# A two-layer FFN behind recurrent attention: where and by which engines the first layer's weights are split into a high and a low part

**Profiler page.** One profiled execution on the slowest core, in us unless ns is written; L12 is line 12 of the kernel. 1 busy time (PEld: TensorE's weight loads), 2 busy tenths in 40 slices (PEclk: granted clock), 3 DMA queues, 4 the chain that ended last, 5 costly groups with the idle time before them and its releaser, 6 DMA issues.

```text
span 1061.6 us, 23791 instructions
## 1 busy us (share of the span) xinstructions
PE 952.6 (90%) x8864; PEld 769.6 (72%) x8864; DVE 621.8 (59%) x1055; ACT 498.3 (47%) x1397; POOL 262.6 (25%) x174
## 2 busy tenths in 40 slices
PE   0254798789999999999999999999999999999998
PEld 0143576567877877787788888888888888888887
DVE  7996768588687879768863433334343343433432
ACT  1254455565656566565756545544233232332322
POOL 7662545273251533425100002340000000000000
PEclk9999999999999999999999999999999999999999
DMA  6524352434334223432410121231001010010000
GB/s 212 142 60 90 90 139 66 117 70 121 83 92 117 60 84 74 121 76 74 107 26 9 58 82 45 90 119 53 7 1 60 0 59 0 0 59 0 30 1 30
DMA packets 66631, 72.31 MB, mean 68 GB/s; under 512 B 32608, under 2 KB 47328, under 8 KB 65120
## 3 DMA queue, kind: packets, MB, share of 16 engines
q1 hardware_dynamic: 52672, 59.01, 19.9%
q10 hardware_dynamic: 13856, 11.89, 4.0%
HBM read 55.93 MB, written 14.94 MB: 67 GB/s over the span
## 4 chain that ended last, share of the span: by engine, by line
PE 74%; DVE 15%; issue 4%; DMA 4%; ACT 3%; ACTq 0%; DVEq 0%; SPq 0%
PE acc_ps L884 12%; PE h_ps L866 11%; PE h_ps L868 11%; PE h_ps L867 11%; PE acc_ps L886 11%; PE acc_ps L888 11%; DVE rk L492 7%; DVE totals L477 3%; DMA stage<-wt_dram 3%; PE a_ps L799 3%; DVE coef L439 1%; PE y_ps L839 1%; PE y_ps L844 1%; PE a_ps L809 1%; PE a_ps L823 1%
## 5 line engine op out<-in xcount | busy, mean ns | idle before, releaser
L866 PE MATMUL h_ps<-x_hi,win_hi 128*128 128x512 f32 x576 | 227.3, 395 | 24.1 <-DVE x_lo L535 10.8
L555 DVE TENSOR_TENSOR g_lo<-h_ps,g_hi 128x512 fp32r<-128x512 f32 x192 | 132.2, 689 | 174.1 <-ACT g_hi L721 174.1
L884 PE MATMUL acc_ps<-g_hi,wout_hi 128*128 128x512 f32 x576 | 233.9, 406 | 0.0
L868 PE MATMUL h_ps<-x_hi,win_lo 128*128 128x512 f32 x576 | 225.9, 392 | 0.0
L721 ACT CAST g_hi<-h_ps 128x512 fp32r<-128x512 f32 x192 | 112.7, 587 | 240.6 <-PE acc_ps L888 188.0
L867 PE MATMUL h_ps<-x_lo,win_hi 128*128 128x512 f32 x576 | 225.6, 392 | 0.0
L888 PE MATMUL acc_ps<-g_hi,wout_lo 128*128 128x512 f32 x576 | 224.9, 390 | 0.4 <-issue 0.4
L886 PE MATMUL acc_ps<-g_lo,wout_hi 128*128 128x512 f32 x576 | 225.2, 391 | 0.0
L866 PEld LDWEIGHTS h_ps<-x_hi,win_hi 128*128 128x128 f32 x576 | 108.9, 189 | 52.6 <-issue 17.9
L545 DVE SCALAR_TENSOR_TENSOR h_ps<-h_ps,g 128x512 f32<-128x512 f32 x96 | 66.8, 696 | 123.5 <-ACT g L716 123.5
L492 DVE TENSOR_TENSOR rk<-rk,totals 112x512 f32<-112x512 f32 x144 | 132.7, 921 | 0.0
(11 more groups left out here) (77 smaller groups left out, 1003.6 us busy)
## 6 DMA issues: line engine op xcount, KB each, us to landing
nat<-nat_dram SPq DMA_DIRECT2D x10, 1152.0 KB, 7.2
rk<-dt_dram SPq DMA_DIRECT2D x48, 192.0 KB, 4.1
stage<-wt_dram SPq DMA_DIRECT2D x19, 384.0 KB, 3.4
a_sb<-coef_dram SPq DMA_DIRECT2D x384, 2.0 KB
stage<-wt_dram ACTq DMA_DIRECT2D x13, 384.0 KB, 3.5
wb<-dt_dram SPq DMA_DIRECT2D x48, 96.0 KB, 3.8
v_sb<-v_dram SPq DMA_DIRECT2D x24, 192.0 KB, 4.0
x_dram<-yt ACTq DMA_DIRECT2D x96, 48.0 KB, 1.7
```

The source lines that it names most:

```text
L555: nc.vector.tensor_tensor(g_lo[:, f % 2], h_ps[f % 2][:], g_hi[:, f % 2].bitcast(F32), ALU.subtract).then_inc(S["g_lo_ready"], 1)
L866: nc.tensor.matmul(h_ps[f % 2][:], win_hi[:, p, c, cols], x_hi[:, c], start=(c == 0), stop=False)
L868: ins = nc.tensor.matmul(h_ps[f % 2][:], win_lo[:, p, c, cols], x_hi[:, c], start=False, stop=(c == KC - 1))
L884: nc.tensor.matmul(acc_ps[m][:], wout_hi[:, f // 2, f % 2, cols], g_hi[:, f % 2], start=(f == 0), stop=False)
```

**Old kernel.**

| what | value |
|---|---|
| time, median of 3 (lowest to highest) | 1064.88 us (1064.08 to 1065.25) |
| profiled execution: its time, its span | 1063.74 us, 1061.6 us |
| PE (TensorE matmul) busy | 952.6 us, 90% |
| PEld (TensorE weight load) busy | 769.6 us, 72% |
| DVE (VectorE) busy | 621.8 us, 59% |
| ACT (ScalarE) busy | 498.3 us, 47% |
| POOL (GpSimd) busy | 262.6 us, 25% |
| chain that ended last | PE 74%, DVE 15%, issue 4%, DMA 4%, ACT 3% |

**Computes.**

```python
# r, k, v, w: (4, 8, 768, 48); u: (8, 48); all float32
for t in range(S):                      # recurrent attention, per batch and head
    kt, vt, rt, wt = k[:, :, t], v[:, :, t], r[:, :, t], w[:, :, t]
    cur = np.einsum('bhd,bhe->bhde', u[None] * kt, vt)
    y[:, :, t] = np.einsum('bhd,bhde->bhe', rt, state + cur)
    state = wt[:, :, :, None] * state + np.einsum('bhd,bhe->bhde', kt, vt)
x = y.transpose(0, 2, 1, 3).reshape(3072, 384)
h = x @ moe_w_in                        # layer 0: 384 -> 2048 -> 384, ELU
x = np.where(h > 0.0, h, np.exp(np.minimum(h, 0.0)) - 1.0) @ moe_w_out
h = x @ moe2_w_in                       # layer 1: the same shapes, SiLU
out = (h / (1.0 + np.exp(-h))) @ moe2_w_out
```

**Patch.** Layer 0's sixteen pieces are all split before the first FFN tile: eight before the attention of tile 0, one more with each of its eight groups. ScalarE still casts the high part. The low part of a layer-0 piece is now made by TensorE, as identity times the raw piece plus minus identity times its high part, summed in PSUM in two halves (in the banks that later hold the FFN's sums), and copied to its place by ScalarE. Two more raw buffers lie in the tile that later holds the input `xn`, so five pieces can be on their way at once; all loads of layer 0 are issued from ScalarE's queue, the first five at the start. POOL keeps the subtraction for layer 1, whose loads have semaphores of their own. SyncE no longer waits for the second low part before it loads the second half's attention inputs.

```diff
--- before.py
+++ after.py
@@ -50,6 +50,7 @@
 PW = KC * 256
 VW = 2 * HD
 STAGE = 3
+RAW = STAGE + 2
 DOUBLE = 7
 TOTALS = sum(PAIRS * (C >> n) for n in range(1, DOUBLE))
 LEVELS = ((64, 1), (32, 2), (16, 4))
@@ -107,6 +108,7 @@
         state = sb("state", [128, BATCH * PAIRS, 2 * HD])
         yt = sb("yt", [ROWS, 2, 2, C])
         ident = sb("ident", [128, 128])
+        minus = sb("minus", [128, 128], F32R)
 
         h_ps = [bank("h_ps0"), bank("h_ps1")]
         acc_ps = [bank(f"acc_ps{m}") for m in range(KC)]
@@ -131,15 +133,33 @@
         S = {n: sem(n) for n in (
 
             "const_loaded", "nat_loaded", "nat1_loaded", "dt_loaded0", "dt_loaded1", "v_loaded0", "v_loaded1",
-            "diag_loaded0", "diag_loaded1", "x_early", "x_loaded", *(f"raw_loaded{x}" for x in range(STAGE)),
+            "diag_loaded0", "diag_loaded1", "x_early", "x_loaded", *(f"raw_loaded{x}" for x in range(RAW)), *(f"raw1_loaded{x}" for x in range(STAGE)),
 
             "c_stored", "x_stored0", "x_stored1", "z_stored",
 
             "zeroed", "pool_chain", "prod_ready", "prod_own", "nat_scaled", "red_done", "dt_chain",
             "levels_done", "ktok_ready", "a8_ready", "a_ready", "kv_ready", "s_updated", "y_done", "yt_ready",
 
-            "w_hi_ready", "w_lo_ready", "x_hi_ready", "x_lo_ready", "h_ready", "t_ready", "e_ready", "g_ready",
+            "minus_ready", "w_hi_ready", "w_rest", "w_lo_ready", "x_hi_ready", "x_lo_ready", "h_ready", "t_ready", "e_ready", "g_ready",
             "g_hi_ready", "g_lo_ready", "down_done", "sum_done", "y_act", "y_dve")}
+
+        spare = xn[:].rearrange("p c t -> p (c t)")
+
+        def raw_weights(layer, k):
+
+            at = k % (RAW, STAGE)[layer]
+            return stage[:, at] if at < STAGE else spare[:, PW * (at - STAGE):PW * (at - STAGE) + PW]
+
+        def raw_loaded(layer, k):
+
+            every = (RAW, STAGE)[layer]
+            return S[f"raw{'' if layer == 0 else 1}_loaded{k % every}"], 16 * (k // every + 1)
+
+        def weights(k):
+
+            kind, p = ORDER[k]
+            hi, lo = ((win_hi, win_lo), (wout_hi, wout_lo))[kind]
+            return (w[:, p].rearrange("p a b -> p (a b)") for w in (hi, lo))
 
         block = ctx.enter_context(nc.Block())
 
@@ -230,17 +250,16 @@
                 src = (x_d if layer == 0 else z_d).rearrange("(c p) (i t) -> i p c t", p=128, t=TOK)[i]
                 sp.dma_start(xn[:], src).then_inc(S["x_loaded"], 16)
 
-            def load_weights(layer, pieces):
+            def load_next_weights(pieces):
                 for k in pieces:
-                    at = 2 * PIECES * layer + k
-                    ready(at - STAGE + 1, "w_lo_ready")
-                    sp.dma_start(stage[:, at % STAGE], wt_d[layer, k]).then_inc(S[f"raw_loaded{at % STAGE}"], 16)
+                    sp.wait_ge(S["w_lo_ready"], 4 * PIECES + max(k - STAGE + 1, 0))
+                    sp.dma_start(raw_weights(1, k), wt_d[1, k]).then_inc(raw_loaded(1, k)[0], 16)
 
             def ffn(layer, i):
                 n = layer * TILES + i
                 first, last = is_tile(i, 0), is_tile(i, TILES - 1)
                 if first and layer == 1:
-                    load_weights(1, range(STAGE + len(NEXT_LAYER), 2 * PIECES))
+                    load_next_weights(range(STAGE + len(NEXT_LAYER), 2 * PIECES))
                 steps = carried(layer, i)
                 for t, b in steps:
                     if t == 1:
@@ -249,7 +268,7 @@
                     load_x(layer, n + 1, i + 1)
                 elif layer == 0:
                     load_x(1, n + 1, 0)
-                    load_weights(1, range(STAGE + len(NEXT_LAYER)))
+                    load_next_weights(range(STAGE + len(NEXT_LAYER)))
                 if (2, 0) in steps:
                     batch(i + 2, 0)
 
@@ -266,9 +285,7 @@
             load_nat(0)
             sp.wait_ge(S["zeroed"], 2)
             load_dt(0, 0)
-            load_weights(0, range(STAGE))
             load_v(0, 0)
-            sp.wait_ge(S["w_lo_ready"], 2)
             sp.dma_start(nat1_rk, nat_d[1, :, 0:2]).then_inc(S["nat1_loaded"], 16)
             sp.dma_start(nat1_w, nat_d[1, :, 2]).then_inc(S["nat1_loaded"], 16)
             load_dt(1, 1)
@@ -385,11 +402,9 @@
 
             def low_weight(k):
 
-                kind, p = ORDER[k % (2 * PIECES)]
-                hi, lo = ((win_hi, win_lo), (wout_hi, wout_lo))[kind]
-                pool.wait_ge(S["w_hi_ready"], k + 1)
-                nc.gpsimd.tensor_tensor(lo[:, p].rearrange("p a b -> p (a b)"), stage[:, k % STAGE],
-                                        hi[:, p].rearrange("p a b -> p (a b)").bitcast(F32),
+                hi, lo = weights(k)
+                pool.wait_ge(S["w_hi_ready"], 2 * PIECES + k + 1)
+                nc.gpsimd.tensor_tensor(lo, raw_weights(1, k), hi.bitcast(F32),
                                         ALU.subtract).then_inc(S["w_lo_ready"], 1)
 
             def ffn(layer, i):
@@ -403,8 +418,6 @@
 
             pool.wait_ge(S["const_loaded"], 32)
             product(pool, nc.gpsimd, 0, 0)
-            for k in range(EARLY):
-                low_weight(k)
             pool.wait_ge(S["prod_own"], SUMS - 1)
             product(pool, nc.gpsimd, 1, 0, count=SUMS)
             for b in range(BATCH):
@@ -669,24 +682,28 @@
                 nc.scalar.copy(state[0:ROWS, PAIRS * b + 2 * j:PAIRS * b + 2 * j + 2].rearrange("p q e -> p (q e)"),
                                kv_early[j]).then_inc(S["s_updated"], 1)
 
-            def high_weight(k):
-
-                layer, order = divmod(k, 2 * PIECES)
-                kind, p = ORDER[order]
-                act.wait_ge(S[f"raw_loaded{k % STAGE}"], 16 * (k // STAGE + 1))
+            def high_weight(layer, k):
+
+                kind, p = ORDER[k]
+                act.wait_ge(*raw_loaded(layer, k))
                 if layer == 1:
-                    last_tile = FC * (TILES - 1)
-                    act.wait_ge(S["h_ready" if kind == 0 else "down_done"], last_tile + 2 * p + 2)
-                dst = (win_hi, wout_hi)[kind]
-                nc.scalar.copy(dst[:, p].rearrange("p a b -> p (a b)"),
-                               stage[:, k % STAGE]).then_inc(S["w_hi_ready"], 1)
-
-            def load_later(k):
-
-                nxt = k + STAGE - 2
-                if STAGE <= nxt < 2 * PIECES:
-                    act.wait_ge(S["w_lo_ready"], k - 1)
-                    act.dma_start(stage[:, nxt % STAGE], wt_d[0, nxt]).then_inc(S[f"raw_loaded{nxt % STAGE}"], 16)
+                    act.wait_ge(S["h_ready" if kind == 0 else "down_done"], FC * (TILES - 1) + 2 * p + 2)
+                hi, _ = weights(k)
+                nc.scalar.copy(hi, raw_weights(layer, k)).then_inc(S["w_hi_ready"], 1)
+
+            def load_weight(k):
+
+                act.dma_start(raw_weights(0, k), wt_d[0, k]).then_inc(raw_loaded(0, k)[0], 16)
+
+            def low_weight(k):
+
+                _, lo = weights(k)
+                for q in range(2):
+                    act.wait_ge(S["w_rest"], 2 * k + q + 1)
+                    nc.scalar.copy(lo[:, PW // 2 * q:PW // 2 * q + PW // 2],
+                                   acc_ps[(2 * k + q) % KC][:, 0:PW // 2]).then_inc(S["w_lo_ready"], 1)
+                if k + RAW < 2 * PIECES:
+                    load_weight(k + RAW)
 
             def high_x(n, c):
                 act.wait_ge(S["x_loaded"], 16 * (n + 1))
@@ -726,7 +743,7 @@
                 end = layer == 1 and last
                 for f in range(FC):
                     for k in weight_steps(layer, first, last, f):
-                        high_weight(k)
+                        high_weight(1, k)
                     if f == FC - 3 and not end:
                         for c in range(KC):
                             high_x(n + 1, c)
@@ -737,8 +754,6 @@
                         slot(i + t, b, s)
                     if f < FC - 2 or not end:
                         high_g(*follow[1:])
-                    for k in weight_steps(layer, first, last, f):
-                        load_later(k)
                 if not end:
                     act.wait_ge(S["down_done"], FC * (n + 1))
                 need(act, S["z_stored"], 16 * n)
@@ -749,9 +764,14 @@
 
             act.dma_start(u_nat[:], u_d).then_inc(S["const_loaded"], 16)
             act.dma_start(ident[:], id_d).then_inc(S["const_loaded"], 16)
-            for k in range(EARLY):
-                high_weight(k)
-                load_later(k)
+            for k in range(RAW):
+                load_weight(k)
+            act.wait_ge(S["const_loaded"], 32)
+            nc.scalar.activation(minus[:], ident[:], ACT.Copy, scale=-1.0).then_inc(S["minus_ready"], 1)
+            for k in range(EARLY + 1):
+                high_weight(0, k)
+                if k > 0:
+                    low_weight(k - 1)
             act.wait_ge(S["zeroed"], 2)
             act.wait_ge(S["s_updated"], BATCH * PAIRS // 2)
             slot(0, 0, 0)
@@ -761,6 +781,9 @@
```

(43 more changed lines are left out.)

**After the run.** Change in run time: -2.6%.

The changed kernel took 1037.59 us (median) against 1064.56 us of the kernel before in the same launches: a ratio of 0.9743, 95% interval 0.9724 to 0.9762, so 27 us faster. In a second set of launches it gave 0.9761 (0.9705 to 0.9817). The profiled execution took 1038.3 us with a span of 1036.2 us, against 1063.74 us and 1061.6 us before.

The account below looks back on a forecast made before the run. VectorE's doubling chain was taken to set the pace until about 95 us, then from 110 us the first FFN tile, its TensorE held up by weight waits. 17 + 6 - 3 = 20 us gained gave 1045 us, range 1034 to 1055.

Parts of the forecast that it names:

- waits on the path there: First FFN tile: ScalarE's waits for landing weight pieces, about 31 us of the first 260, go; ceiling 23 us, 17 counted.
- the clock: First FFN tile: TensorE's mean clock at 0.99 instead of 0.95 would take off about 4 us, within the 23 us ceiling.
- The term that was mis-sized: Start of the kernel: 6 us gained from six early subtractions gone from POOL, less 3 us for later decay data.
- VectorE freed from POOL's subtractions: Start: six early subtractions leave POOL, so VectorE steps are no longer slowed beside them; 6 us gained.
- decay data that land later: Start: five weight loads go ahead of the first decay data, whose landing at 13.1 us starts VectorE's chain; 3 us lost.
- the count of four: Start: four VectorE steps slowed beside POOL's subtractions, each losing 1.6 us (2.30 us in place of 0.69), 6 us in all.
- fit into idle time: Before 95 us: ScalarE's added casts and copies, about 1.7 us a piece, and TensorE's splits should fit their idle time.
- The feared case: Attention groups: splits starved for weight data delay all eight by 3 us, ending at 1069 us; slower was given 0.04.

**Why the prediction was right, and which of its terms was mis-sized.**

The prediction was 1045 us, range 1034 to 1055, faster with a chance of 0.94. Measured were 1037.59 us, 0.9743 of before (0.9724 to 0.9762): inside the range, in the forecast direction, by 27 us where 20 were forecast.

**The main cause.** The largest part of the gain comes from ScalarE, which no longer waits for weight pieces in the midst of the first FFN tile. The prediction said so (waits on the path there, at most 23 us, 17 counted). The proof is the kernel before with nothing changed but each load issued at the start of a cast and not 3 to 6 us behind it: ScalarE's 24.1 us of idle time ahead of its casts went to 0.0, the first tile shrank from 132.2 to 114.6 us, and the kernel took 0.9874 of its time (0.9837 to 0.9912), about 13 of the 27 us. With the whole change the tile took 112.3 us. Of its 19.9 us, 14.4 are idle time of TensorE that went (21.2 to 6.8) and 5.4 are busy time, of which 4.8 lie behind three stalls that were followed by matmuls at the lower clock level; the prediction had put the clock at about 4.

**What the prediction left out of the tile.** It gave no price to the ten casts and ten subtractions that leave the tile. Two runs have this work in the tile but no waits: the one with the loads issued sooner, 114.6 us, and the changed kernel with the work put back on data already there, 115.7 us. The changed kernel took 112.3 and, in a second profile, 111.1 us, so the work is worth some 2 to 5 us of the tile. The subtractions alone gave a tile of 117.9 us, the casts alone 114.8; but a tile with the same work, the second behind the first, took from 93.4 to 100.0 us in the profiles of these runs, so how the work's share divides between the two stays open.

**The term that was mis-sized: the start.** The prediction added 6 us for VectorE freed from POOL's subtractions, by a count of four slowed steps at 1.6 us each, and took off 3 us for decay data that land later: 3 us net. Measured were 7.4 us (first FFN matmul at 102.58 in place of 109.98 us). The data came 2.3 us later (15.44 against 13.13 us), near the 3. VectorE's work up to the end of its chain fell by 8.7 us (24.27 + 58.50 to 22.65 + 51.40), not 6. The hand-over from the chain to the first matmul became 1.0 us shorter (13.98 to 12.98 us), which was not in the sum. The step that came out too small is the count of four. In the kernel before five steps of VectorE ran beside a subtraction, at 15.01, 17.23, 19.27, 29.39 and 35.11 us; they took 2.30, 1.78, 2.29, 2.28 and 2.29 us, and steps of the same shapes without POOL beside them 0.69, 0.19, 0.69, 0.95 and 0.69: 7.7 us more in all. The gain does not show up where the subtractions were. Only 1.6 of the 8.7 us come before 38 us and 7.1 after: POOL does its work in order, so its products for the next half moved up from 36.8 to 27.7 us and slowed VectorE there (a step of the 0.69 us shape took 2.29 us at 30.66 us), no longer between 42 and 52 us. With six subtractions put back at the start, the first FFN matmul came 5.9 us later (108.50 against 102.58 us), though the earlier loads stayed; so POOL's subtractions are the cause of most of the 7.4 us. The whole time of that run, 0.9796 of before (0.9743 to 0.9849), is too wide to show it by itself.

The Trainium skill, "SBUF — State Buffer", section "Who interferes with whom", says that a VectorE instruction with two inputs in SBUF contends with a GpSimd instruction that reads SBUF, and that `tensor_reduce` never does. The trace agrees: the product of 112x512 took 0.69 us alone and 2.30 beside a subtraction, while the same two sums (`tensor_reduce`) of VectorE took 1.40 us beside a subtraction (before, at 22.89 us) and 1.41 us with POOL idle (after, at 20.42 us).

**What was right and what did not come.** ScalarE's casts and its copies out of PSUM (TensorE's accumulator memory) and TensorE's splits did fit into idle time ahead of the first tile: VectorE, which sets the pace there, stayed busy without a gap (51.40 of 51.40 us), and the hand-over behind it did not grow. The feared case, splits that hold up every attention group by 3 us, did not come; the eight groups went faster, 58.5 to 51.4 us. About 1.8 us of the tile's gain was given back in later tiles of the profiled execution; in a second profile of the same kernel it was not (last copy 815.3 us behind the first, 815.6 before), so it is not a steady effect of the change. Both parts of the gain came as they were named; what was off are sizes, 17 us forecast and 19.9 measured in the tile, 3 and 7.4 at the start.

**What to carry to other kernels.**

When an engine with work of its own also waits for a load, look at how long before the wait the load is issued: issuing it 3 to 6 us sooner, with no other change, gave here 17.6 of the 19.9 us that moving the whole work away gave in the tile, and about half of the whole gain. Price work that leaves POOL by counting every step of VectorE beside it (here five and not four), and follow what POOL does next in order, since that moves forward and collides elsewhere. Then add what a stall of TensorE costs behind it, in matmuls at the lower clock: 1.4 to 1.8 us behind each of three stalls of 3.2 to 5.1 us here.

**What the runs showed of the hardware.**

A short stall of TensorE can cost nearly as much again afterwards. In a later tile of the changed kernel it waited 1.97 us for VectorE's low part, having worked before that at the higher level of 2.4 GHz, and then ran eight matmuls at the lower one of 1.2 GHz:

```profile
369.06 0.39 PE L926 MATMUL acc_ps<-g_hi,wout_lo 128*128 128x512 f32 x1
371.41 0.70 PE L904 MATMUL h_ps<-x_hi,win_hi 128*128 128x512 f32 x1 [1.97 <-DVE g_lo L568]
371.91 0.63 PE L905 MATMUL h_ps<-x_lo,win_hi 128*128 128x512 f32 x1
...
374.47 0.62 PE L905 MATMUL h_ps<-x_lo,win_hi 128*128 128x512 f32 x1
374.90 0.43 PE L906 MATMUL h_ps<-x_hi,win_lo 128*128 128x512 f32 x1
```

Matmuls follow each other 0.43 us apart there and 0.23 us apart before and after, so these eight lost about 1.6 us. Not every stall does it: one of 2.67 us ahead of 185.06 us in the same execution was followed by matmuls 0.23 us apart. Where such stalls fall differs between executions: the three tiles right behind the first took 92 to 100 us in these profiles, most of them 93 to 95. What decides was not tried.
